# A long convolution ahead of two MLPs: folded third stage, fourth stage by table, and no transposes

## The edit

Stage 3 makes only 61 cosine and 59 sine columns for each channel instead of 240 columns in two accumulated products; ScalarE copies the half from the imaginary part, and VectorE writes its difference and its sum with the other half to two mirrored places. The twiddle moves into a table for each of 61 groups of stage 4, streamed from HBM, so the twiddle products on VectorE and the sums on GpSimd go. In stage 4 the data are the stationary operand (128 columns: 64 channels, each with its mirror), the table of 104 columns moves, and the result comes out with channels on the partitions. All 16 groups of stage 4 run in one stretch after stage 3 of the second half. The 8 transposes of each MLP tile go; x, v and the output are reordered on the host, x also by tile. The products x * v for the second half run on GpSimd ahead of its stage 1. Stages 1 and 2 and the MLP matmuls stay as they are in number and shape; the centring of the tables changes only numbers and which sides are mirrored.

```diff
-    t3 = 2 * np.pi * np.outer(f + 0.5, b - (B - 1)) / L
-    twiddle = np.concatenate([np.cos(t3), np.sin(t3)], axis=1)
-    inv4 = np.concatenate([np.cos(t1.T), -np.sin(t1.T)], axis=1) * (2.0 / L)
...
+    j = np.array([LOW, *range(1, LOW), 0])
+    t3 = 2 * np.pi * (np.outer(b, j) % B) / B
+    inv3 = np.concatenate([np.cos(t3), np.sin(t3[:, 1:LOW]), -np.cos(t3), np.zeros((B, 3))], axis=1)
+    t4 = [2 * np.pi * np.outer(f + 0.5, (a - A // 2) * B + j) / L for j in range(1, LOW + 1)]
+    t4.append(2 * np.pi * np.outer(f + 0.5, (a - A // 2) * B + B) / L)
+    signs = [-1.0] * (LOW - 1) + [1.0, 1.0]
+    inv4 = np.concatenate([np.concatenate([np.cos(t), s * np.sin(t)], axis=1) for t, s in zip(t4, signs)], axis=1) * (2.0 / L)
...
+    Y = [carve(big, A, h * Y_HALF, LOW, 2, 2, HC)[0] for h in range(2)]
...
-    def combine_y(h, n):
...
+    def s3_parts(q):
+        parts = slot[q][0:A].rearrange("p k (c w) -> p (k c) w", c=2)
+        return parts[:, :, 0:W3], parts[:, :, W3:2 * W3]
...
+    def copy_low(g, q):
+        first, second = s4_banks(q)
+        nc.scalar.copy(XT[0:HC, 2 * g], first[0:HC])
+        nc.scalar.copy(XT[HC:D, 2 * g], second[HC:D]).then_inc(xt_low, 1)
...
+        nc.vector.tensor_copy(to[0:HC], first[HC:D, 0:n][:, ::step])
+        nc.vector.tensor_copy(to[HC:D], second[0:HC, 0:n][:, ::step]).then_inc(xt_high, 1)
...
+            pe.wait_ge(t4_in[g % RING], 16 * (g // RING + 1))
+            blocks = [(i, TB * g + i, t4[:, g % RING, i]) for i in range(TB)]
+        for i, j, table in blocks:
+            for h, bank in enumerate(s4_banks(q)):
+                for r in range(2):
+                    mm = nc.tensor.matmul(bank[:, i * A:(i + 1) * A], Y[h][:, j, r].rearrange("p m c -> p (m c)"),
+                                          table[0:A, r * A:(r + 1) * A], start=r == 0, stop=r == 1)
+        mm.then_inc(s4_full, 1)
...
+        for g in range(RING, JG):
+            sp.wait_ge(s4_full, s4_units(g - RING))
+            load_t4(g)
+            if g == RING + 3:
+                load_w(2)
+            if g == RING + 5:
+                load_w(3)
...
         def make_u(h, i):
...
+            nc.gpsimd.tensor_tensor(v, v, x, ALU.mult).then_inc(u_made, 1)
+            pool.wait_ge(u_made, h * PIECES + i + 1)
+            nc.gpsimd.tensor_tensor(to[:, :, 0:LOW], v[:, :, 0:LOW], v[:, :, LOW:B], ALU.add)
+            nc.gpsimd.tensor_tensor(to[:, :, ODD:BR], v[:, :, 0:LOW], v[:, :, LOW:B], ALU.subtract)\
+                .then_inc(u_folded, 1)
...
-        nc.gpsimd.tensor_copy(w_hi[3][:, :], u_buf[:, 3 * DFF:4 * DFF]).then_inc(w_hi_made[3], 1)
+                for i in range(PIECES):
+                    make_u(1, i)
...
+            for k in range(N3):
+                q, c4 = k % RING, slice(4 * k, 4 * k + 4)
+                re, im = s3_parts(q)
+                act.wait_ge(full[q], used["s3", h][q] + k // RING + 1)
+                for r, edge in ((0, re[:, :, 0:LOW + 1:LOW]), (1, im[:, :, LOW - 1:B:LOW])):
+                    nc.scalar.copy(Y[h][:, LOW - 1, r, ::1 - 2 * h, c4].rearrange("p m c -> p c m"), edge)
+                if k >= 2:
+                    act.wait_ge(free[(k - 2) % RING], used["s3", h][(k - 2) % RING] + (k - 2) // RING + 1)
+                nc.scalar.copy(im_copy[h][:, k % 2], im).then_inc(im_copied, 1)
+        make_hi(0)
+        for g in range(JG - LATE):
+            act.wait_ge(s4_full, g + 1)
...
-            def twiddle(k):
...
+                re, _ = s3_parts(q)
+                low, high = (Y[h][:, 0:LOW - 1, :, m, c4].rearrange("p j r c -> p c r j") for m in (h, 1 - h))
+                re2 = re.rearrange("p c (r j) -> p c r j", r=2)[:, :, :, 1:LOW]
+                im2 = im_copy[h][:, k % 2].rearrange("p c (r j) -> p c r j", r=2)[:, :, :, 0:LOW - 1]
+                dve.wait_ge(im_copied, h * N3 + k + 1)
+                nc.vector.tensor_tensor(low, re2, im2, ALU.subtract)
+                nc.vector.tensor_tensor(high, re2, im2, ALU.add).then_inc(free[q], 1)
...
+            for e in range(4):
+                for r in range(2):
+                    at = e % 2 * 256 + r * W3
+                    mm = nc.tensor.matmul(slot[q][0:A, e // 2, at:at + W3], P[h][:, :, r, 4 * k + e],
+                                          t3[:, r * (LOW + 1):r * (LOW + 1) + W3], start=True, stop=True)
...
-                        mm = nc.tensor.matmul(slot[q][0:A, e // 2, at:at + 2 * B], P[:, :, r, 4 * k + e],
-                                              t3[:, (1 - r) * B:(3 - r) * B], start=r == 0, stop=r == 1)
...
-                    mm = nc.tensor.matmul(slot[q][0:A, 0, 0:4 * B], t4[:, r, :],
-                                          Y[:, k % YS, r].rearrange("p c b -> p (c b)"), start=r == 0, stop=r == 1)
-                mm.then_inc(full[q], 1)
-            for stage_no, k in inverse:
-                if h == 0 and (stage_no, k) == inverse[-1]:
-                    step1(0, 1)
-                if stage_no == 3:
...
+            for k in range(N3):
+                step3(k, h)
+        for k, spare in ((N3 - 4, 1), (N3 - 3, 2), (N3 - 2, 2)):
+            q = k % RING
+            pe.wait_ge(free[q], used["s3", 1][q] + k // RING + 1)
+            spare_products(q, spare)
+        y_made(pe, 1)
+        for n, g in enumerate(EARLY):
+            if n >= RING:
+                pe.wait_ge(xt_low, n - RING + 1)
+                pe.wait_ge(xt_high, n - RING + 1)
+            step4(pe, g, n % RING)
...
-            sp.dma_start(out_d[:, r * TB:(r + 1) * TB, :], rows[:, :, :]).then_inc(out_dma, 16)
+                load_x(r + 3)
+            sp.wait_ge(y_copied, r + 1)
+            sp.dma_start(out[:, r * TN:(r + 1) * TN], yT[:, :]).then_inc(out_dma, 16)
...
+            nc.gpsimd.tensor_tensor(stage[:, :], XT[:, t], x_tile[t % 2][:, :], ALU.mult).then_inc(staged, 1)
...
-                    act.wait_ge(in_trans, t + 2)
-                    input_hi(0, in_ps)
+                    act.wait_ge(staged, t + 2)
+                    input_hi(0, stage[:, :])
...
-        def transpose_in(t):
-            pe.wait_ge(staged, t)
-            for b in range(TB):
-                mm = nc.tensor.transpose(in_ps[:, b * A:(b + 1) * A], stage[:, b, :], ident[0:A, 0:A])
-            mm.then_inc(in_trans, 1)
-        def transpose_out(t):
-            pe.wait_ge(y_copied, t + 1)
-            for b in range(TB):
-                mm = nc.tensor.transpose(out_ps[:, b * D:(b + 1) * D], yT[:, b * A:(b + 1) * A], ident[:, :])
-            mm.then_inc(out_trans, 1)
```

More of the change, by code:

```diff
@@ L72, in constant_tables, with s4_units, tile_rows, by_channel_rows @@
     return {"fwd1": np.concatenate([fwd1, fwd1 * decay_a[:, None]], axis=1), "fwd2": fwd2, "inv3": inv3,
-            "twiddle": twiddle, "inv4": inv4, "net": net, "identity": np.eye(128)}
-def build(nc, x, v, pos_emb, w_in1, w_out1, w_in2, w_out2,
-          fwd1, fwd2, inv3, twiddle, inv4, net, identity, out):
+            "inv4": inv4, "net": net, "identity": np.eye(128)}
+def s4_units(g):
+    return g + 1 + (g >= JG - LATE)
+def tile_rows(t):
+    g = t // 2
+    if t % 2 == 0:
+        return [TB * g + i for i in range(TB)]
+    if g == JG - 1:
+        return [B - 1, *range(B - 1 - LOW + 1, B - 1 - LOW + TB)]
+    return [B - 1 - TB * (g + 1) + i for i in range(TB)]
+TILE_ORDER = [b for t in range(NT) for b in tile_rows(t)]
+def by_channel_rows(z):
+    rows = z.reshape(A, B, D)
+    return np.concatenate([rows[:, :LOW], rows[:, :LOW - 1:-1]], axis=1).transpose(0, 2, 1)
+def by_tile(z):
+    return z.reshape(A, B, D)[:, TILE_ORDER].transpose(2, 1, 0).reshape(D, S)
+def from_tiles(z):
+    out = np.empty((A, B, D), z.dtype)
+    out[:, TILE_ORDER] = z.reshape(D, B, A).transpose(2, 1, 0)
+    return out.reshape(S, D)
+def build(nc, x_ch, v_ch, x_t, pos_emb, w_in1, w_out1, w_in2, w_out2,
+          fwd1, fwd2, inv3, inv4, net, identity, out):
     F32 = mybir.dt.float32
@@ L107, in build @@
         conv = conv_buffers(sb)
-        first_tile = ps[:, 1, 0:TN], mlp["stage"], mlp["ident"], sem("mlp_ident_in"), sem("staged"), sem("in_trans")
+        XT = conv["big"][:, HR:HR + S].rearrange("p (t n) -> p t n", n=TN)
+        first = {name: sem(name) for name in (
+            "s4_full", "xt_low", "xt_high", "x_t_in0", "x_t_in1", "staged", "x1_hi", "x1_lo")}
         w_hi_made = [sem(f"w_hi_made{m}") for m in range(4)]
@@ L114, in build @@
         block = ctx.enter_context(nc.Block())
[L115 to L118, removed]
+        late = convolution(nc, block, sem, ALU, ACT, ds, F32, ps, conv, mlp, XT, weights, first,
+                           x_ch, v_ch, x_t, pe_d, net, fwd1, fwd2_d, inv3, inv4, identity)
@@ L121, in conv_buffers @@
+        mlps(nc, block, sem, ALU, ACT, ds, F32, XT, ps, mlp, weights, first, late, x_t, out)
 def conv_buffers(sb):
     return {
-        "big": sb("big", [128, 2 * ZF]),
-        "Y": sb("y_ring", [A, YS, 2, 4, B]),
+        "big": sb("big", [128, BIG]),
+        "u_zone": sb("u_zone", [128, U_ZONE]),
+        "t3": sb("t3", [B, 184]),
```

(127 more changed lines are left out.)

526 lines of the change are left out of this document (224 added, 302 removed).

## The computation

```python
h_filt = (np.maximum(pos_emb @ w1, 0.0) @ w2) * np.exp(-0.01 * np.arange(S))[:, None]
u = x * v                                   # S = 12480 rows, D = 128 channels
y = irfft(rfft(u, n=2 * S) * rfft(h_filt, n=2 * S), n=2 * S)[:S]   # along the rows
z = x * y
z = np.square(np.maximum(z @ moe_w_in, 0.0)) @ moe_w_out           # 128 -> 2048 -> 128
h = z @ moe2_w_in
return (h / (1.0 + np.exp(-1.702 * h))) @ moe2_w_out               # 128 -> 2048 -> 128
```

## Baseline

| what | value |
|---|---|
| time, median of 3 | 1535.76 us (1535.67 to 1536.65) |
| the profiled execution | 1535.55 us, its span 1533.4 us |
| TensorE busy (PE) | 1510.5 us, 99% |
| TensorE weight load (PEld) | 1435.8 us, 94% |
| VectorE, ScalarE, GpSimd busy | 974.9, 976.6, 293.9 us |
| chain of waits | PE 93%; POOL 3%; issue 1%; DVE 1%; ACT 1% |
| matmuls of stage 3 (L773) | 512 records, 108.6 us busy |
| matmuls of stage 4 (L784) | 128 records, 56.7 us busy |

### One profiled run, no edit

The page is one execution under the profiler, slowest core; times in us unless marked ns, Lnnn a source line. Parts: engine busy times, 40 slices in busy tenths (PEclk is TensorE's granted clock), DMA queues, the critical chain, the costliest instruction groups (busy, mean ns, idle before and its releaser), DMA issues.

```text
span 1533.4 us, 22454 instructions
## 1 busy us (share of the span) xinstructions
PE 1510.5 (99%) x7842; PEld 1435.8 (94%) x7842; DVE 974.9 (64%) x1287; ACT 976.6 (64%) x1309; POOL 293.9 (19%) x303
## 2 busy tenths in 40 slices
PE   8999999999999999999999999999999999999998
PEld 6998879888789999999999999999999999999997
DVE  3677777765556666666666666666666666666664
ACT  6642116321467777777777777777777777777775
POOL 4727990667500000000000000000000000000000
PEclk9999999999999999999999999999999999999999
DMA  8525700440000000000000000000000000000000
GB/s 194 105 54 122 134 18 9 111 148 12 6 6 12 12 11 11 11 11 11 11 11 11 11 11 11 11 11 11 11 11 11 17 16 11 11 11 6 6 6 12
DMA packets 72665, 47.08 MB, mean 31 GB/s; under 512 B 53583, under 2 KB 65215, under 8 KB 72375
## 3 DMA queue, kind: packets, MB, share of 16 engines
q1 hardware_dynamic: 71857, 45.80, 12.1%
q10 hardware_dynamic: 774, 0.83, 0.2%
HBM read 40.23 MB, written 6.39 MB: 30 GB/s over the span
## 4 chain that ended last, share of the span: by engine, by line
PE 93%; POOL 3%; issue 1%; DVE 1%; ACT 1%; DMA 0%; ACTq 0%; SPq 0%; POOLq 0%; DVEq 0%
PE ps L1021 24%; PE ps L1023 23%; PE ps L1022 23%; PE ps L716 6%; PE ps L754 6%; PE ps L773 4%; PE ps L784 2%; PE ps L695 2%; POOL y_ring L349 1%; POOL y_ring L350 1%; PE ps L1015 1%; PE ps L688 1%; PE ps L1009 1%; DVE act_lo L996 0%; PE ps L680 0%
## 5 line engine op out<-in xcount | busy, mean ns | idle before, releaser
L996 DVE TENSOR_TENSOR act_lo<-act_f,act_hi 128x832 fp32r<-128x832 f32 x480 | 488.1, 1027 | 113.9 <-ACT act_hi L950 105.7
L994 DVE CAST act_hi<-act_f 128x832 fp32r<-128x832 f32 x240 | 166.9, 695 | 289.3 <-ACT act_f L945 289.3
L1021 PE MATMUL ps<-act_hi,w_hi 128*128 128x416 f32 x960 | 344.7, 359 | 3.9 <-DVE act_lo L996 3.9
L1021 PE MATMUL ps<-in_hi,w_hi 128*128 128x416 f32 x960 | 338.2, 352 | 5.1 <-DVE in_lo L967 3.3
L1023 PE MATMUL ps<-act_hi,w_lo 128*128 128x416 f32 x960 | 339.2, 353 | 0.0
L1022 PE MATMUL ps<-in_lo,w_hi 128*128 128x416 f32 x960 | 336.4, 350 | 0.0
L1022 PE MATMUL ps<-act_lo,w_hi 128*128 128x416 f32 x960 | 336.3, 350 | 0.0
L1023 PE MATMUL ps<-in_hi,w_lo 128*128 128x416 f32 x960 | 334.7, 349 | 0.0
L940 ACT ACTIVATE relu<-ps 128x832 f32<-128x832 f32 x240 | 208.2, 868 | 144.7 <-PE ps L1023 140.8
L947 ACT ACTIVATE act_f<-ps 128x832 f32<-128x832 f32 x240 | 207.1, 863 | 117.8 <-PE ps L1023 117.8
L945 ACT ACTIVATE act_f<-relu 128x832 f32<-128x832 f32 x240 | 216.0, 900 | 23.6 <-DVE act_lo L996 1.9
(11 more groups left out here) (71 smaller groups left out, 1309.0 us busy)
## 6 DMA issues: line engine op xcount, KB each, us to landing
f_ring<-in_fwd SPq DMA_DIRECT2D x52, 240.0 KB, 2.6
big<-in_v SPq DMA_DIRECT2D x20, 312.0 KB
out<-rows SPq DMA_DIRECT2D x30, 208.0 KB
u_buf<-in_x SPq DMA_DIRECT2D x29, 208.0 KB
big<-in_x SPq DMA_DIRECT2D x16, 312.0 KB
big<-in_pos_emb SPq DMA_DIRECT2D x40, 78.0 KB
u_buf<-in_moe_w_in SPq DMA_DIRECT2D x2, 1024.0 KB, 8.6
y_ring<-in_x SPq DMA_DIRECT2D x2, 312.0 KB
```

Source lines behind the costliest of these rows:

```text
L994: nc.vector.tensor_copy(hi[:, :, :], f[:, :, :]).then_inc(hi_done, 1)
L996: nc.vector.tensor_tensor(lo[:, :, :], f[:, :, :], hi[:, :, :].bitcast(F32), ALU.subtract)\
L1021: nc.tensor.matmul(to, w_hi[w][:, cols], hi, start=first, stop=False)
```

## Expected

TensorE was taken to bound the kernel throughout. The inverse was to give -20 us (-104 - 52 + 82 + 51 + 3), the MLPs' transposes about 22 less and their entry about 5 less: 1489 us, range 1464 to 1509.

## Timing with the edit

New time over old: 0.983, so faster.

The changed kernel takes 1510.1 us where the kernel before takes 1535.7 us: a ratio of 0.983 (95% interval 0.981 to 0.986), 25.6 us less. The profiled execution took 1510.09 us, its span is 1508.3 us.

A forecast was written before the change was run, and what follows sets the result against it.

The forecast's parts named there:

- strided weight loads of stage 3: Stage 3 after the change: loads of 0.255 us no longer hidden, estimated pace 0.16 us a record, 82 us in all.
- streamed far enough ahead: Tables streamed from HBM: claimed to arrive early enough; no time was counted for them.
- inverse of both halves before: Stages 3 and 4 before the change: 104 and 52 us by columns; the inverse was to change by -20 us.
- stage 4 after: Stage 4 after: 488 records held by loads of 128 contiguous columns at about 0.105 us, 51 us.
- drain between stages 3 and 4: Seam between stages 3 and 4 after the change: claimed to add 3 us.
- MLP part with its entry: MLPs: about 22 us from transposes removed and about 5 us at the first tile, 27 in all.
- stage 3 paced by columns: Lower end of the range, 1464 us: stage 3 at 0.101 us a record, 52 us in all.
- slow case: Stages 3 and 4 at full load durations, 0.255 and about 0.19 us: about 1576 us; chance of slower 0.04.
- The transposes would give back 22 us: MLP tiles: eight transposes go, four take 0.35 us, so 30 tiles give back about 22 us.
- GpSimd makes the second half's products in some 40 us: Second half's u on GpSimd: some 40 us, while stage 3 and the filter part of stage 1 need 100.
- The entry of the MLPs would give 5 us: Head of the MLPs: first tile made during stage 4, with the missing last transposes, gives about 5 us.

The follow-up runs named there:

- all three repairs: Changed kernel with second-half and stage 4 table loads behind the filter tables, GpSimd's products held back, and weight splits inside stage 4: 1495.0 to 1495.7 us, ratio 0.974.

## Looking back

### Why the prediction was wrong

The forecast was 1489 us, 47 less, with a range of 1464 to 1509. The kernel got faster for the reasons given, but by 25.6 us, and at 1510.1 us it fell just outside the range. The main cause of the gain is the MLP part: its eight transposes for each tile are gone, and from its first matmul to the end it takes 1110.4 us where it took 1131.4. The kernel before with 177 of its 240 transposes left out was 17.4 us faster. The convolution ahead of the MLPs gave only 4.1 us.

Two steps of the forecast failed. It priced the strided weight loads of stage 3 at 0.16 us for a record, and they took 0.180: 10 us. And it put the gaps in and behind stage 2 at nothing, because the tables would be "streamed far enough ahead". They were not, and stage 2 grew by 6.0 us; another 2.8 us went to a wait before stage 3, where GpSimd's early products slow VectorE. Had either step held, the kernel would have come out inside the range: with 0.16 us for a record near 1500 us (an estimate), and with the loads moved behind the tables of stage 2 it measured 1502 us.

| term | predicted | measured |
|---|---|---|
| inverse of both halves before | 156 us | 159.7 us (81.7 and 78.0) |
| stage 3 after | 82 us | 92.2 us (46.4 and 45.8) |
| stage 4 after | 51 us | 54.5 us |
| drain between stages 3 and 4 | 3 us | 3.0 us |
| new gaps in and behind stage 2 | none | 8.8 us (4.4 + 1.6 + 2.8) |
| MLP part with its entry | -27 us | -23.3 us |
| sum | -156 + 82 + 51 + 3 - 27 = -47 us | -159.7 + 92.2 + 54.5 + 3.0 + 8.8 - 23.3 = -24.5 us |

The span itself is 25.1 us shorter; stage 1 of the first half also starts 0.6 us earlier. The 159.7 us before hold some 3 us in which TensorE waited for GpSimd's sums behind the twiddle, which the forecast had left out, and the change took them away. Three sums of the forecast are slightly off and matter little: 30 tiles at twice 0.35 us are 21 us and not 22, stage 3 paced by columns gives 1459 us as a lower end and not 1464, and its slow case, 1576 us, leaves out the drain of 3 us. The gain is 1.7%. If the chances are read with a margin of 2% either way for "same", the forecast had given this outcome a chance of 0.02.

- *Halving the columns of stage 3 would not halve its time, because its strided weight loads no longer hide.* Right, and the strongest part of the forecast; the size was off. 0.16 us for a record was estimated, 0.180 measured. With 60 moving columns in place of 120 the stage took the same 45.7 us, with weights from neighbouring elements 28.0 us. So the loads pace it. The mechanism held, and the term missed by 10 us, the largest miss of one term.
- *Stage 4 would be held by loads of 128 columns at about 0.105 us.* Near: 0.112 measured, and the same 53.8 us when a quarter of its columns was left out. So columns do not hold it; that the loads do was not shown by changing them.
- *The transposes would give back 22 us.* Right: with 177 of them left out of the kernel before, it was 17.4 us faster, 0.098 each, which makes 24 us for all 240 (21 to 27).
- *The tables are streamed far enough ahead.* This failed, and the forecast gave no row for it. In the first half the program puts 1.6 MB of x and v into the queue ahead of the tables of stage 2, in the second the first tables of stage 4, and TensorE starved: stage 2 took 49.4 and 46.6 us, not 45.0. With those loads moved behind, stage 2 took 45.0 us in both halves and the kernel 1502 us, 8 less.
- *GpSimd makes the second half's products in some 40 us, beside a time of 100.* It took 42 us. The time beside it was 69 us (stage 3 and the filter part of stage 1), and that was enough; the forecast's own 41 us for a half of stage 3 would have given 64 and not 100. What was not asked is whom GpSimd hinders: VectorE's last combination, on which stage 3 waits, took 2.18 + 1.41 us, not 0.43 + 0.42. With GpSimd held back until then TensorE waited 0.46 us in place of 3.21, and the kernel took 1506 us, 4 less, of which the trace gives 3.4 to this edit.
- *The entry of the MLPs would give 5 us.* None of it can be seen. The first tile is indeed ready: the 2.3 us between the inverse and the first MLP matmul went. But the part with its entry is only 23.3 us shorter, which the transposes alone account for. Inside it TensorE still waits for VectorE's first low part beside GpSimd's last weight splits: 3.16 us before, 2.69 after, with a clock of 0.91 over 38 us in both. With the splits made earlier VectorE's operation took 1.03 us and not 3.07, and the kernel took 1503 us, 7 less, 6.3 of it in the MLP part. The kernel before could probably have had this gain as well; that was not tested.

Two of the three gaps in front of the MLPs cost more than their length. After the wait of 2.47 us in the first stage 2 the next 176 records took 39.9 us, and 38.2 after the one of 1.38 us in the second: 1.7 us for a clock that fell to 1.2 GHz. After the wait of 3.21 us stage 3 took 46.4 and not 45.8 us, since the strided loads hardly feel the clock. With all three repairs the kernel took 1495.4 us, 40 less than before, and its clock was 1.000: the seams, the places where one stage hands over to the next, were worth 14.7 us, of which some 6 had been there before the change, and the mis-sized strided loads 10. The forecast had summed the work and priced no gap in or behind stage 2.

What stays open: when the clock falls after a gap. In two other runs waits of 2.40 and 2.77 us at the same place of stage 2 left it at 1.00 (38.2 us for the same 176 records). And why the strided load was 0.180 us and not the 0.16 estimated was not followed further.

### What to carry to other kernels

- When matmuls are made shorter, price the weight load and not the columns: a load of 104 strided fp32 columns held a record at 0.18 us here, one of neighbouring elements at 0.10, and the moving operand pays for a stride as well (0.50 us for 0.217). A layout has to be counted on both sides, where it is written as weights and where it is moved.
- When a change frees an engine or a queue, ask what starts in the freed time and whom it meets. Here early loads met the tables of stage 2, and early GpSimd work met VectorE's last step before a barrier; moving the loads behind removed both waits and won 8 us. A third collision, GpSimd's weight splits beside VectorE's first low part, was older than the change, and moving the splits won 6 to 7 us more.
- In a kernel that TensorE bounds, a gap of 2 to 3 us can cost more than its length: in these runs the clock fell after most such gaps, though not after all.

### What the runs showed of the hardware

- The strided weight load has a step between a distance of 8 bytes (0.10 us for a record of 104 columns) and 16 bytes (0.19); from there to 512 bytes it stays at 0.18 to 0.19.
- The moving operand pays for a stride too: 0.50 us for a record of 256 columns that lie 416 bytes apart, 0.217 for neighbours.
- The pace of the strided load does not follow TensorE's clock: 0.179 us at a granted clock of 0.52, 0.179 to 0.180 at 1.00. The 0.52 was granted in a stretch where only 60 columns moved with each strided load, while the profile shows PE busy all through it.
- The Trainium skill, "TensorE: Matmul & The Clock Gate", section "LDWEIGHTS (loading the stationary operand)", gives the columns divided by 1.2 as the load's nanoseconds, an estimate of 107 ns for 128 columns and 87 for 104. The trace comes near the first with 112 ns for a record of stage 4; with 104 strided columns it has 180.
